# First MLP: token groups standing in the down-product, taken two chunks behind

**Profile.** How to read it: one execution, slowest core, us unless ns; L and a number is a source line. 1 busy time by engine, 2 the same in 40 slices (tenths; PEclk the granted TensorE clock), 3 DMA queues, 4 the chain that set the end, 5 groups by cost and what they waited for, 6 DMA issues and landing times.

```text
span 1132.9 us, 18870 instructions
## 1 busy us (share of the span) xinstructions
PE 1126.9 (99%) x6006; PEld 1028.7 (91%) x6007; DVE 868.5 (77%) x2090; ACT 643.2 (57%) x1502; POOL 427.5 (38%) x405
## 2 busy tenths in 40 slices
PE   9999999999999999999999999999999999999998
PEld 7999999999999999999999888888888888888887
DVE  6888888888888888888444798997666897666675
ACT  7876656566666565655344555565445565444453
POOL 6997777777777776775244000000000000000000
PEclk9999999999999999999999999999999999999999
DMA  8353212112121121220212645578211178211054
GB/s 293 120 182 107 84 64 91 63 62 91 63 91 62 63 91 62 81 82 12 104 38 71 227 149 213 205 252 284 77 53 59 38 247 273 94 40 73 1 192 162
DMA packets 35800, 130.72 MB, mean 115 GB/s; under 512 B 3472, under 2 KB 7952, under 8 KB 33424
## 3 DMA queue, kind: packets, MB, share of 16 engines
q1 hardware_dynamic: 34528, 128.14, 33.2%
q10 hardware_dynamic: 1200, 1.70, 0.4%
HBM read 106.24 MB, written 23.59 MB: 115 GB/s over the span
## 4 chain that ended last, share of the span: by engine, by line
PE 94%; POOL 3%; DMA 1%; DVE 1%; issue 1%; ACT 1%; SPq 0%; DVEq 0%; POOLq 0%; ACTq 0%
PE bank L833 15%; PE bank L835 15%; PE bank L834 15%; PE bank L839 10%; PE bank L840 10%; PE bank L841 10%; PE pair_ps L839 5%; PE pair_ps L840 5%; PE pair_ps L841 5%; PE pair_ps L853 2%; PE pair_ps L924 2%; POOL w_first L730 1%; POOL kq L715 0%; DMA y_stage<-w 0%; DMA pairs_early<-pairs 0%
## 5 line engine op out<-in xcount | busy, mean ns | idle before, releaser
L774 POOL TENSOR_TENSOR g_lo<-g_raw,g_hi 128x384 fp32r<-128x384 f32 x96 | 97.5, 1016 | 78.8 <-ACT g_hi L1249 78.8
L840 PE MATMUL bank<-yc,ws 128*128 128x512 f32 x324 | 126.0, 389 | 0.0
L839 PE MATMUL bank<-yc,ws 128*128 128x512 f32 x324 | 126.0, 389 | 0.0
L841 PE MATMUL bank<-yc,ws 128*128 128x512 f32 x324 | 126.0, 389 | 0.0
L1249 ACT ACTIVATE g_hi<-g_raw 128x384 fp32r<-128x384 f32 x128 | 67.3, 526 | 92.2 <-DVE g_raw L1625 88.9
L1581 DVE STREAM_TRANSPOSE pt_turned<-prob 32x128 f32<-32x128 f32 x384 | 115.5, 301 | 4.6
L1211 ACT ACTIVATE prob<-prob,neg_max 96x128 f32<-96x128 f32 x220 | 85.7, 391 | 45.4 <-DVE neg_max L1555 45.2
L1625 DVE SCALAR_TENSOR_TENSOR g_raw<-g_neg,al,bank 128x384 f32<-128x384 f32 x128 | 78.7, 614 | 42.6 <-ACT g_neg L1241 39.6
L1241 ACT ACTIVATE g_neg<-bank 128x384 f32<-128x384 f32 x128 | 62.9, 491 | 81.0 <-PE bank L835 80.5
L1419 ACT ACTIVATE p_split<-p_all 128x512 fp32r<-128x512 f32 x126 | 77.2, 630 | 53.1 <-PE bank L841 39.3
L1601 DVE TENSOR_REDUCE x_raw<-pair_ps 64x384 f32<-64x768 f32 x56 | 53.2, 950 | 60.7 <-PE pair_ps L924 60.6
(11 more groups left out here) (197 smaller groups left out, 3227.6 us busy)
## 6 DMA issues: line engine op xcount, KB each, us to landing
wo_parts<-wo_dram SPq DMA_DIRECT2D x42, 768.0 KB, 4.8
u_raw<-units SPq DMA_DIRECT2D x53, 576.0 KB, 3.7
wr<-w_ab SPq DMA_DIRECT2D x18, 1024.0 KB, 5.1
wo_dram<-wo_stage SPq DMA_DIRECT2D x14, 768.0 KB, 8.7
y_dram<-y_stage SPq DMA_DIRECT2D x6, 768.0 KB, 4.2
out<-o_stage SPq DMA_DIRECT2D x9, 512.0 KB, 4.7
y_stage<-w SPq DMA_DIRECT2D x16, 256.0 KB, 2.9
wr<-y_dram SPq DMA_DIRECT2D x8, 512.0 KB, 5.6
```

What stands on the lines that cost most here:

```text
L774: nc.gpsimd.tensor_tensor(g_lo[:, j % 2], g_raw[:, :], g_hi[:, j % 2].bitcast(F32), ALU.subtract)\
L839: nc.tensor.matmul(out_ap, w_hi, m_hi, start=first, stop=False, skip_group_check=True)
L840: nc.tensor.matmul(out_ap, w_hi, m_lo, start=False, stop=False, skip_group_check=True)
L841: return nc.tensor.matmul(out_ap, w_lo, m_hi, start=False, stop=True, skip_group_check=True)
```

**Timings so far.**

- time, median of 3: 1134.01 us (1133.8 to 1134.32)
- the profiled execution's own time: 1134.74 us
- its span: 1132.9 us
- TensorE matmul busy: 1126.9 us (99%)
- TensorE weight load busy: 1028.7 us (91%)
- VectorE busy: 868.5 us (77%)
- ScalarE busy: 643.2 us (57%)
- GpSimd busy: 427.5 us (38%)
- granted TensorE clock: 1.00 in every stretch looked at
- DMA: 130.72 MB in 35800 packets

**Reference program.**

```python
# attention: 4 batches, 8 heads, 768 tokens, head size 64; chunks of 32 queries see
# 8 memory keys, 16 keys to the left, their own 32 and 8 to the right
x = attention(q, k, v, mem_k, mem_v)          # 3072 tokens x 512
h = x @ w_in                                  # 512 -> 2048
g = np.maximum(h, 0.0) + alpha * np.minimum(h, 0.0)
y = g @ w_out                                 # 2048 -> 512   (first MLP: "up", bend, "down")
out = ((y @ w_a) * (y @ w_b)) @ moe2_w_out    # 512 -> 1536 -> 512 (second MLP)
```

**Change tried.** In the first MLP's down-product the operands change places: 128 tokens of g stand, and the 512 columns of the weight chunk move, in three token groups instead of four feature groups. The accumulating banks then hold tokens on partitions, so VectorE empties three banks with 32x32 block transposes, and 16 transfers per tile put the blocks in their places in `y_dram`, whose layout becomes [feature][token group][feature group][token]. From the second tile on TensorE's order in a step is scores, up, values, up, down, down, where the down-products are those of the two chunks before. g has a second raw buffer, the up-products take three banks in turn, and the other engines' orders follow. All stores of y go over SyncE's queue; the one of the last tile comes behind the first part of the output weights.

```diff
+GROUPS = TOK // P
+QUADS = P // CHUNK
+Y_STORES = 16 * QUADS * QUADS
...
-        y_stage = at("y_stage", YS, [P, KT, TOK])
+        g_raw_odd = at("g_raw_odd", 4 * TOK, [P, TOK])
+        y_stage = at("y_stage", YS, [P, GROUPS, MODEL])
...
-            def store_y(t):
-                sp.wait_ge(y_act_done, t + 1)
-                sp.wait_ge(y_dve_done, t + 1)
-                sp.dma_start(y_dram[:, :, bass.ds(t * TOK, TOK)], y_stage[:, :, :]).then_inc(y_stored, 16)
+            def store_y(t, q):
+
+                rows = y_stage[CHUNK * q:CHUNK * (q + 1)].rearrange("p g (k m b) -> p m g k b", m=QUADS, b=CHUNK)
+                for m in range(QUADS):
+                    sp.dma_start(y_dram[CHUNK * m:CHUNK * (m + 1), bass.ds(t * GROUPS, GROUPS), :,
+                                        CHUNK * q:CHUNK * (q + 1)], rows[:, m]).then_inc(y_stored, 16)
...
                     if n == 1:
                         load_wo()
+                        sp.wait_ge(y_turned, TILES * GROUPS)
+                        for q in range(QUADS):
+                            store_y(TILES - 1, q)
                         load_wo_last()
...
                 w = slot(2 * j + 1)
-                for f in range(KT):
-                    c = slice(f * P, (f + 1) * P)
-                    last = three(acc[f][:, 0:TOK], w[:, 0, c], w[:, 1, c], g_hi[:, j % 2], g_lo[:, j % 2],
+                for i in range(GROUPS):
+                    if j == 0 and not first_tile:
+                        pe.wait_ge(y_turned, t * GROUPS - (GROUPS - 1 - i))
+                    m = slice(i * P, (i + 1) * P)
+                    last = three(acc[i][:, :], g_hi[:, j % 2, m], g_lo[:, j % 2, m], w[:, 0], w[:, 1],
                                  j == 0, j == CH1 - 1)
...
+            def paired_tile(t, attention):
+
+                x_at = pe.snap(parity(t) * (KT * TOK)) if not isinstance(t, int) else parity(t) * KT * TOK
+                for c in range(HEADS):
+                    u = (t + 1) * HEADS + c
+                    scored = attention == 2 or (attention == 1 and c < HEADS - 1)
+                    if scored:
                         score(u + 1, (c + 1) % 2)
+                    up(t, 2 * c, x_at, False)
+                    if attention:
+                        mix(u, c, scored)
+                    up(t, 2 * c + 1, x_at, False)
                     if c:
-                        down(t, 2 * c - 1, first)
-                    elif not first:
+                        down(t, 2 * c - 2, False)
+                        down(t, 2 * c - 1, False)
+                    else:
+                        down(t - 1, CH1 - 2, False)
                         down(t - 1, CH1 - 1, False)
...
             def empty_y(t):
                 dve.wait_ge(down_done, (t + 1) * CH1)
-                if not isinstance(t, int) or t >= 1:
-                    dve.wait_ge(y_stored, t * 16)
-                nc.vector.tensor_copy(y_stage[:, 2], acc[2][:, 0:TOK])
-                nc.vector.tensor_copy(y_stage[:, 3], acc[3][:, 0:TOK]).then_inc(y_dve_done, 1)
+                if t >= 1:
+                    dve.wait_ge(y_stored, t * Y_STORES)
+                for i in range(GROUPS):
+                    nc.vector.transpose(y_stage[:, i], acc[i][:, :]).then_inc(y_turned, 1)
...
-    y_dram = nc.dram_tensor("y_dram", (P, KT, BATCH * SEQ), F32, kind="Internal").ap()
+    y_dram = nc.dram_tensor("y_dram", (P, BATCH * SEQ // P, KT, P), F32, kind="Internal").ap()
```

More of the change, by code:

```diff
@@ L311, in half_bank, with up_bank, raw_g @@
             return acc[(2 * g + half) % 3]
[L313 to L317, removed]
+        def up_bank(t, j):
+            if isinstance(t, int) and t == 0:
+                return acc[3] if j % 2 else h_ps
+            return (pt_ps, acc[3])[j // 2 % 2] if j % 2 else h_ps
+        def raw_g(t, j):
+            first, last = (isinstance(t, int) and t == i for i in (0, TILES - 1))
+            return g_raw_odd if j % 2 and not last and not (first and j < CH1 - 1) else g_raw
         def score_parts(b):
@@ L634, in _ @@
             load_y_first()
+            sp.wait_ge(y_turned, (TILES - 1) * GROUPS)
+            for q in range(QUADS):
+                store_y(TILES - 2, q)
             load_ab(0)
@@ L808, in _ @@
             tile(TILES - 2, 1)
+            lo_g(TILES - 2, CH1 - 1)
             def lo_ws(k):
@@ L931, in up @@
                 n = t * CH1 + j
-                h = up_bank(first_tile, j)
-                if not first_tile:
+                h = up_bank(t, j)
+                if not first_tile and j % 2:
+                    pe.wait_ge(g_done, n - 3)
+                elif not first_tile or j >= 2:
                     pe.wait_ge(g_done, n - 1)
-                elif j >= 2:
-                    pe.wait_ge(g_done, n)
                 if first_tile:
@@ L959, in down, with first_tile @@
                     pe.wait_ge(w_lo_done, 2 * j + 2)
-                elif j == 0:
-                    pe.wait_ge(y_act_done, t)
-                    pe.wait_ge(y_dve_done, t)
                 w = slot(2 * j + 1)
-                for f in range(KT):
-                    c = slice(f * P, (f + 1) * P)
-                    last = three(acc[f][:, 0:TOK], w[:, 0, c], w[:, 1, c], g_hi[:, j % 2], g_lo[:, j % 2],
+                for i in range(GROUPS):
[3 more added lines that the diff above has]
+                    last = three(acc[i][:, :], g_hi[:, j % 2, m], g_lo[:, j % 2, m], w[:, 0], w[:, 1],
                                  j == 0, j == CH1 - 1)
                 last.then_inc(down_done, 1)
-            def tile(t, attention):
-                first = isinstance(t, int) and t == 0
-                x_at = pe.snap(parity(t) * (KT * TOK)) if not isinstance(t, int) else parity(t) * KT * TOK
+            def first_tile():
+                t, x_at = 0, 0
                 for c in range(HEADS):
                     u = (t + 1) * HEADS + c
-                    if first and c == 0:
+                    if c == 0:
                         up(t, 0, x_at, True, steps=range(1, KT))
@@ L985, in tile @@
                         continue
-                    up(t, 2 * c, x_at, first)
-                    if first and c == 1:
+                    up(t, 2 * c, x_at, True)
+                    if c == 1:
                         down(t, 1, True)
@@ L994, in tile @@
                         continue
-                    if first:
-                        transpose_probs(u)
-                    if attention == 2 or (attention and c < HEADS - 1):
+                    transpose_probs(u)
+                    score(u + 1, (c + 1) % 2)
+                    down(t, 2 * c - 1, True)
+                    up(t, 2 * c + 1, x_at, True, (u, c, True))
+                    if c < HEADS - 1:
+                        down(t, 2 * c, True)
+            def paired_tile(t, attention):
[4 more added lines that the diff above has]
+                    if scored:
                         score(u + 1, (c + 1) % 2)
+                    up(t, 2 * c, x_at, False)
+                    if attention:
+                        mix(u, c, scored)
+                    up(t, 2 * c + 1, x_at, False)
                     if c:
-                        down(t, 2 * c - 1, first)
-                    elif not first:
+                        down(t, 2 * c - 2, False)
+                        down(t, 2 * c - 1, False)
+                    else:
+                        down(t - 1, CH1 - 2, False)
                         down(t - 1, CH1 - 1, False)
-                    values = (u, c, attention == 2 or c < HEADS - 1) if attention else None
-                    up(t, 2 * c + 1, x_at, first, values)
-                    down(t, 2 * c, first)
             keep_busy(8)
@@ L1030, in _ @@
             mix_early(PAIRS - 1, 1)
-            tile(0, 2)
-            pe.wait_ge(g_done, CH1)
+            first_tile()
             with pe.Fori(1, TILES - 2) as t:
-                tile(t, 2)
-            tile(TILES - 2, 1)
-            tile(TILES - 1, 0)
+                paired_tile(t, 2)
+            paired_tile(TILES - 2, 1)
+            paired_tile(TILES - 1, 0)
             def open_bank(bank_of, mat):
@@ L1153, in _ @@
                         if n == 0 and k == K_M1:
+                            down(TILES - 1, CH1 - 2, False)
                             down(TILES - 1, CH1 - 1, False)
@@ L1200, in hi_w, with exps @@
                 nc.scalar.activation(slot(n)[:, 0], w_stage(n), ACT.Copy).then_inc(w_hi_done, 1)
[L1202 to L1210, removed]
+            def exps(u, b, src, dst, blocks=range(BLOCKS)):
+                if blocks[0] == 0:
+                    act.wait_ge(neg_done, u + 1)
+                    if src is prob:
+                        act.wait_ge(transposed, u)
+                    elif u >= 3:
+                        act.wait_ge(transposed, u - 2)
+                for i in blocks:
                     last = nc.scalar.activation(dst[:, i, :], src[:, i, :], ACT.Exp,
@@ L1213, in exps @@
```

(125 more changed lines are left out.)

99 lines of the change are left out of this document (40 added, 59 removed).

**Predicted.** TensorE was taken to bound the whole kernel, with negligible waits in the first MLP. From 1134 us, 5 us gained on down-products and 2 us lost at tile boundaries gave 1131 us, range 1127 to 1140 us.

**After the run.** New time over old: 1.0067, so slower.

| | before | after |
|---|---|---|
| time, median | 1134.16 us (4 runs, 1133.8 to 1134.93) | 1142.05 us (4 runs, 1141.03 to 1142.42) |
| ratio | | 1.0067 (95% interval 1.005 to 1.0085) |
| span of the profiled execution | 1132.9 us | 1140.6 us |
| TensorE busy | 1126.9 us | 1130.5 us |
| VectorE busy | 868.5 us | 891.8 us |

What follows compares the result with a forecast made beforehand.

Steps and rivals of the forecast that it cites:

- buys slack where nothing waits: First MLP, running two chunks behind: said to add slack where nothing waits, with no gain or loss counted for it.
- 0.3 us per tile end: At six tile boundaries, VectorE's three transposes and values placed earlier after the scores: about 0.3 us lost each, 2 us in all.
- an estimate of 2 to 3.5: VectorE at each tile: three 128x512 transposes put at 2 to 3.5 us, from 0.31 us for one of 32x128.
- The gain was forecast at 5 us: First MLP's down-products: twelve matmuls (2.08 us) become nine (2.04 us), about 0.04 us less each, 5 us over 128.
- the columns streamed stayed the same: Each down-product in the first MLP: 4,608 columns streamed before and after, so only the fixed part of three matmuls goes.
- The strongest way to the other side: Last tile's store takes 20 us, third pair's input weights come some 10 us late, ScalarE and TensorE stop: 1139 us; slower 0.26.

Runs made afterwards that it cites:

- the hand-over made little by little: Changed kernel with its first tile finished as before and the second tile moving to the new order by seven pieces, then six, down to one: 1145.28 us, ratio 1.0103.

**Why the prediction was wrong.**

The time was forecast at 1131 us, 3 under the kernel before; it came out at 1142.05 us, 7.9 over it.

**The main cause is the new order of work.** With the operands exchanged alone, in the old order, the kernel took 1136.27 us against 1134.22 for the kernel before beside it; the full change took 1142.05. So 5.8 us of the 7.9 come only with the order, two chunks behind, and it costs at two kinds of places. The new order with the operands as before was not run, so what it would cost without the exchange is not shown.

*The hand-over from the first tile to the second, 5.2 us.* The prediction held that being two chunks behind "buys slack where nothing waits", and gave the transition no term at all. This is the step that failed most. Up to the values of a step, TensorE in the new order has done two down-products and half an up-product less than in the old one, 2 x 2.06 + 1.05 = 5.2 us of work. So at the transition TensorE comes to the scores and values that much earlier, but the attention does not: from the first tile's last values to the fourth values behind them it takes 37.36 us before (98.56 to 135.92) and 37.92 us after (99.58 to 137.50), of which 0.6 us are the tile end's: the same time, with 5.2 us less done in it. TensorE idled for 0.74 and 2.78 us, and ran for about 4 us at half its clock (0.96 us for three matmuls instead of 0.52), which cost some 1.6 us more: 5.1 us together. The work put off was paid for at the other end: from the last values' first matmul to the first of the second MLP it is 70.1 us before and 73.1 after, and one more down-product (2.0 us) follows inside the second MLP. Two other ways to arrange the transition did not bring the time back. With one of the waiting down-products put back into the first tile and the second tile's first values behind both up-products, the kernel took 1141.48 us, and a single wait of 3.9 us stood behind those values; with the whole first tile finished as before it took 1140.75 us, with 3.2 us of idle time spread over the two steps behind and no half clock. That the loss equals the work put off is read from these traces and not shown by a run of its own; that a slow transition would avoid it was tried in a form that met other waits (1145.28 us) and stays open.

*The tile ends, 6 x 0.6 = 3.6 us.* The prediction saw the place and part of the mechanism: three transposes on VectorE push back the turn of the probabilities, and the new order asks for the values sooner. It put this at 0.3 us per tile end, 2 us in all, from the 0.6 us that GpSimd's residual of the probabilities had to spare before. But another wait ended last: VectorE's reading of the next head's scores, whose banks the values are written into. Its spare time in an ordinary step fell from 0.70 to 0.24 us with the new order, and at one of the tile ends it was done at 276.79 us, the residual at 276.68, and the values started at 276.84. With transposes of 32 columns instead of 512 (most of y is left out), and nothing else changed, the steps at the tile ends fell from 9.8 to 9.22 us and the kernel took 1138.06 us, 4.0 less. The transposes were not dearer than thought (1.90 us for three, against an estimate of 2 to 3.5). In the old order the same transposes made no step longer from the second tile's end on: those at the tile ends were 9.29 or 9.30 us like the rest, and one step of 9.69 us stood behind the first tile. It takes both, the longer VectorE work and the shorter way from scores to values (3.60 us before, 2.56 after).

**The gain was forecast at 5 us and the steps gave 1.7.** The term was nine matmuls at the second MLP's pace of 0.226 us in place of twelve at 0.173 us, 0.04 us for each of 128 down-products. The matmuls with g standing came every 0.229 us, so a down-product gained 0.02 us; the step of two fell from 9.26 to 9.22 us, and 43 steps between the transition and the end of the attention give 1.7 us. In the old order the pace was 0.231 us, the untouched up-products slowed from 0.1752 to 0.1773 us, and the step rose to 9.29 us: there the exchange lost 2 us. The pace taken from one stretch did not hold in another, by 1 to 2 parts in a hundred, and that is the size of the whole gain. What sets those 3 to 4 ns was not found; it is not the attention running beside, since the last tile, without it, has the same 0.229 us.

**What was right.** TensorE was the engine to count, and the columns streamed stayed the same. The strongest way to the other side, a last store that holds up the second MLP's weights, was near in its time (1139 us) by luck and wrong in its place: that store, 6,144 pieces of 128 bytes, took 13.27 us to issue, but the weights behind it issued when the kernel's general delay let them, 7.66 us later than before, and the second MLP lost nothing. The Trainium skill, in "DMA: Bandwidth & Descriptors", Specifications, says that transfers under 512 bytes fall into read-modify-write and below line rate. The trace agrees as far as it goes: the transfers of 48 KB in such pieces land in 3.0 us (median), where the kernel before landed 768 KB in 4.2 us. No wait of TensorE in these runs comes from it.

The sum in the profiles: 5.2 for the transition, 3.6 for the tile ends, less 1.7 for the steps, is 7.1 us. The first tile's last values also came 1.0 us later in the profile after (99.58 against 98.56 us), but with the same first tile up to there another run had them at 97.35 us, so that is scatter between executions. Together 8.1, for a span that is 7.7 us longer.

**What to carry to other kernels.**

Putting an engine's work further behind moves it across every dependence that stays where it was: count the work that leaves the place before each hand-off, and see whether the other engines can deliver that much earlier; if not, the engine loses that amount once, as TensorE lost some 5 us here, and pays the work at the end. A busier helper engine costs nothing while the way to its consumer is long, and costs at once when the order shortens that way, so look at both together. To size such a loss, look at every wait of the consumer, those for a bank to come free among them, in the order that is to be: the chain with the least to spare before need not be the one that ends last. A gain of a few parts in a hundred per instruction is to be measured in the place where it is to work, not taken from another stage's pace.

**What the runs showed of the hardware.**

The granted clock of TensorE fell to 0.50 (1.2 GHz) behind idle times of 0.74 us (up to 101.99 us) and 2.78 us (up to 107.59 us), and behind a single one of 3.9 us; it stayed at 1.00 where 0.67, 0.18, 0.48 and 1.91 us of idle time were spread over 9 us. It also stayed at 1.00 behind a single idle time of 3.28 us, in the run with the hand-over made little by little. Of that kernel's four executions two had a mean granted clock of 1.000 and took 1143.88 (the traced one) and 1143.93 us, two had 0.997 and took 1146.63 and 1147.22 us: whether the clock fell differed between executions of one kernel. Three matmuls of 384 columns took 0.96 us at the lower level and 0.52 us at the upper. The Trainium skill, in "TensorE: Matmul & The Clock Gate", What's actually happening, says that the throttled state is the default and that activity releases it. The trace agrees: with TensorE busy throughout behind the idle time, the clock was back at 1.00 in the window from 112.6 us.

A VectorE transpose of 128x512 float32 out of PSUM took 0.674 us (median of 24), one of 32x128 out of SBUF 0.301 us, and one of 128x32 out of PSUM 0.172 us (median of 21, in the run with short transposes). Sixteen times the columns took 3.9 times as long, so scaling a small one's time by columns puts a large one too high.
